# A recurrence with two expert layers: the first three block inverses by halves of the heads, and a later place for some maxima on VectorE

## The diff under test

The first three inverses (EARLY = 3) run each step of a level for the first four pairs of heads and then for the other four. The second share uses banks 5, 6 and 7. The semaphores `p_t`, `e_t`, `p_x`, `e_x`, `p_xt` and `e_xt` go up by one for each share, and steps of those inverses that are not shared raise them by two. For the tiles 2, 3 and 4 of every expert unit but the last, VectorE's maximum with the third product stands behind the mask of the level that follows it, and no longer ahead of it.

```diff
@@ -28,6 +28,7 @@
 TT = NT // PB
 LEVELS = (2, 4, 8, 16, 32)
 NL = len(LEVELS)
+EARLY = 3
 NX = NL + 2
 LAG = 2
 GT = 3
@@ -200,6 +201,25 @@
         CUT_AT += [(2, i) for i in (0, 1, 1, 2, 3, 4, 5, 6, 7, 8, 9, 10)]
         assert len(CUT_AT) == len(PIECES)
 
+
+
+        def shares(g):
+            return (slice(0, NPP // 2), slice(NPP // 2, NPP)) if g < EARLY else (slice(0, NPP),)
+
+
+        SECOND = {P_T: 5, P_X: 6, P_XT: 7}
+
+        def of_share(bk, i):
+            return bk if i == 0 else SECOND[bk]
+
+        def through(n, per):
+
+            return n + min(n, EARLY * per)
+
+        def upto(per, n, g, i):
+
+            return through(n, per) + i + 1
+
         def first(g):
             return g % NCH == 0
 
@@ -209,6 +229,10 @@
         def unit_of(g):
 
             return (g - 1) // 2 - 1 if g % 2 and g >= 3 else None
+
+
+        BEHIND = (2, 3, 4)
+        assert all(PREP[FILLED[m] + 1] == ("t", m) for m in BEHIND)
 
         def ends(g):
 
@@ -482,12 +506,12 @@
         @block.tensor
         def _(pe):
 
-            def tiles(bk, lhs, rhs, n=C, start="each", passes_on=False):
+            def tiles(bk, lhs, rhs, n=C, start="each", passes_on=False, pairs=slice(0, NPP)):
 
                 o, final = pt(bk), None
-                for pp in range(NPP):
+                for pp in range(pairs.start, pairs.stop):
                     for rr in HALF:
-                        fresh = start == "each" or (start == "first" and pp == 0)
+                        fresh = start == "each" or (start == "first" and pp == pairs.start)
                         final = nc.tensor.matmul(o[rr, pp, 0:n], lhs[rr, pp, :], rhs[rr, pp, 0:n], start=fresh,
                                                  stop=not passes_on, skip_group_check=start != "each")
                 return final
@@ -532,26 +556,30 @@
                     final.then_inc(p_n, 1)
                 if kind == "seed":
                     pe.wait_ge(x0_ok, g + 1)
-                    pe.wait_ge(e_x, NX * g)
+                    pe.wait_ge(e_x, through(NX * g, NX))
                     pe.wait_ge(e_yt, g)
-                    tiles(P_X, xt_b, eyes(eye_b), start="first").then_inc(p_x, 1)
-                    tiles(P_XT, eyes(eye_b), xt_b, start="first")
+                    for i, pps in enumerate(shares(g)):
+                        tiles(of_share(P_X, i), xt_b, eyes(eye_b), start="first", pairs=pps).then_inc(p_x, 1)
+                    for i, pps in enumerate(shares(g)):
+                        tiles(of_share(P_XT, i), eyes(eye_b), xt_b, start="first", pairs=pps)
                 if kind == "t":
                     pe.wait_ge(n_ok, g + 1)
-                    pe.wait_ge(e_x, NX * g + 1 + k)
-                    tiles(P_T, n_b, x_b).then_inc(p_t, 1)
+                    for i, pps in enumerate(shares(g)):
+                        pe.wait_ge(e_x, upto(NX, NX * g + k, g, i))
+                        tiles(of_share(P_T, i), n_b, x_b, pairs=pps).then_inc(p_t, 1)
                 if kind == "g":
-                    pe.wait_ge(e_t, NL * g + k + 1)
-                    pe.wait_ge(e_xt, NL * g + k)
-                    if k < NL - 1:
-                        tiles(P_X, xt_b, t_b, start="none").then_inc(p_x, 1)
-                    tiles(P_XT, t_b, xt_b, start="none").then_inc(p_xt, 1)
+                    for i, pps in enumerate(shares(g)):
+                        pe.wait_ge(e_t, upto(NL, NL * g + k, g, i))
+                        pe.wait_ge(e_xt, upto(NL, NL * g + k - 1, g, i) if k else through(NL * g, NL))
+                        if k < NL - 1:
+                            tiles(of_share(P_X, i), xt_b, t_b, start="none", pairs=pps).then_inc(p_x, 1)
+                        tiles(of_share(P_XT, i), t_b, xt_b, start="none", pairs=pps).then_inc(p_xt, 1)
                 if kind == "x0":
-                    pe.wait_ge(e_xt, NL * (g + 1))
-                    tiles(P_X, xt_b, eyes(eye_b), start="first").then_inc(p_x, 1)
+                    pe.wait_ge(e_xt, through(NL * (g + 1), NL))
+                    tiles(P_X, xt_b, eyes(eye_b), start="first").then_inc(p_x, len(shares(g)))
                 if kind == "r":
                     pe.wait_ge(a_ok, g + 1)
-                    pe.wait_ge(e_x, NX * g + NL + 1)
+                    pe.wait_ge(e_x, through(NX * g + NL + 1, NX))
                     tiles(P_T, nf, xf).then_inc(p_r, 1)
                 if kind == "yt":
                     pe.wait_ge(e_r, g + 1)
@@ -561,7 +589,7 @@
                     pe.wait_ge(e_yt, g + 1)
                     tiles(P_X, xt_b, t_b, start="none")
                     tiles(P_X, xt_b, rl_b, start="none")
-                    tiles(P_X, yt_b, t_b, start="none").then_inc(p_x, 1)
+                    tiles(P_X, yt_b, t_b, start="none").then_inc(p_x, len(shares(g)))
                 if kind == "ak":
                     pe.wait_ge(scaled, 2 * g + 2)
                     pe.wait_ge(e_y, g)
@@ -598,7 +626,7 @@
                     final.then_inc(p_z, 1)
                 if kind == "u":
                     pe.wait_ge(e_z, g + 1)
-                    pe.wait_ge(e_x, NX * (g + 1))
+                    pe.wait_ge(e_x, through(NX * (g + 1), NX))
                     pe.wait_ge(e_bt, g + 1)
                     tiles(P_D, zt, xf).then_inc(p_u, 1)
                     crossed(P_C, xf, zt, D).then_inc(p_u, 1)
@@ -705,20 +733,23 @@
                     act.wait_ge(e_n, g + 1)
                     copy(n_b[:, :, :], nf[:, :, :]).then_inc(n_ok, 1)
                 if kind == "seed":
-                    act.wait_ge(p_x, NX * g + 1)
-                    copy(x_b[:, :, :], pt(P_X)).then_inc(e_x, 1)
+                    for i, pps in enumerate(shares(g)):
+                        act.wait_ge(p_x, upto(NX, NX * g, g, i))
+                        copy(x_b[:, pps, :], pt(of_share(P_X, i))[:, pps, :]).then_inc(e_x, 1)
                 if kind == "g":
                     if x < NL - 1:
-                        act.wait_ge(p_x, NX * g + 2 + x)
-                        copy(x_b[:, :, :], pt(P_X)).then_inc(e_x, 1)
-                    act.wait_ge(p_xt, NL * g + x + 1)
-                    copy(xt_b[:, :, :], pt(P_XT)).then_inc(e_xt, 1)
+                        for i, pps in enumerate(shares(g)):
+                            act.wait_ge(p_x, upto(NX, NX * g + 1 + x, g, i))
+                            copy(x_b[:, pps, :], pt(of_share(P_X, i))[:, pps, :]).then_inc(e_x, 1)
+                    for i, pps in enumerate(shares(g)):
+                        act.wait_ge(p_xt, upto(NL, NL * g + x, g, i))
+                        copy(xt_b[:, pps, :], pt(of_share(P_XT, i))[:, pps, :]).then_inc(e_xt, 1)
                 if kind == "yt":
                     act.wait_ge(p_yt, g + 1)
                     copy(yt_b[:, :, :], pt(P_XT)).then_inc(e_yt, 1)
                 if kind in ("x0", "c"):
-                    act.wait_ge(p_x, NX * g + NL + (1 if kind == "x0" else 2))
-                    copy(xf[:, :, :], pt(P_X)).then_inc(e_x, 1)
+                    act.wait_ge(p_x, through(NX * g + NL + (1 if kind == "x0" else 2), NX))
+                    copy(xf[:, :, :], pt(P_X)).then_inc(e_x, len(shares(g)))
                 if kind == "bt":
                     act.wait_ge(p_bt, g + 1)
                     for h in range(2):
@@ -870,8 +901,12 @@
                 if kind == "t":
                     if g == 0:
                         dve.wait_ge(s_const, NC_FIRST + 6 * (x + 1))
-                    dve.wait_ge(p_t, NL * g + x + 1)
-                    nc.vector.tensor_tensor(t_b[:, :, :], pt(P_T), wide(level_mask[x]), ALU.mult).then_inc(e_t, 1)
+                    for i, pps in enumerate(shares(g)):
+                        dve.wait_ge(p_t, upto(NL, NL * g + x, g, i))
+                        nc.vector.tensor_tensor(t_b[:, pps, :], pt(of_share(P_T, i))[:, pps, :], wide(level_mask[x])[:, pps, :],
+                                                ALU.mult).then_inc(e_t, 1)
+                if kind == "t" and x in BEHIND and unit_of(g) is not None:
+                    maximum(unit_of(g), x, 2)
                 if kind == "r":
                     dve.wait_ge(p_r, g + 1)
                     nc.vector.scalar_tensor_tensor(t_b[:, :, :], pt(P_T), -1.0, wide(eye), ALU.mult, ALU.add).then_inc(e_r, 1)
@@ -932,16 +967,19 @@
                     experts(kind, g, *x)
 
             def experts(kind, u, m, j):
-                if kind == "h" and j > 0:
-                    dve.wait_ge((e1c, e1m)[j - 1], u * M1 + m + 1)
-                    dve.wait_ge(p1, u * (3 * M1) + 3 * m + j + 1)
-                    h, o = h_t[:, (u * M1 + m) % HR, :], bank[P_E[(3 * m + j) % 3]][:, 0:NT]
-                    nc.vector.tensor_tensor(h, o, h, ALU.max).then_inc((e1m, e1)[j - 1], 1)
+                if kind == "h" and j > 0 and not (j == 2 and m in BEHIND and u < UNITS - 1):
+                    maximum(u, m, j)
                 if kind == "x2" and m == M1 - 1:
                     for t in range(KT):
                         dve.wait_ge(e2h, u * KT + t + 1)
```

(6 more changed lines are left out.)

## The program it belongs to

```python
for t in range(S):
    kt, vt, rt = (k[:, :, t], v[:, :, t], r[:, :, t])
    wt, at, bt = (w[:, :, t], a[:, :, t], b[:, :, t])
    y[:, :, t] = np.einsum('bhd,bhde->bhe', rt, state)
    Sa = np.einsum('bhde,bhe->bhd', state, at)
    state_decay = state * wt[:, :, None, :] - np.einsum('bhd,bhe->bhde', Sa, bt)
    state = state_decay + np.einsum('bhd,bhe->bhde', vt, kt)
...
h = np.maximum(np.maximum(x @ w1, x @ w2), x @ w3)      # 320 -> 768
x = h @ w_out                                           # 768 -> 320
...
h = x @ w_in                                            # 320 -> 2048
sp = np.where(h > 20.0, h, np.log1p(np.exp(np.minimum(h, 20.0))))
g = h * np.tanh(sp)
return g @ w_out                                        # 2048 -> 320
```

## Where the time went without the edit

| what | before |
|---|---|
| time, median of 3 runs | 1179.68 us (1176.84 to 1180.12) |
| time of the profiled execution | 1179.59 us |
| its span | 1177.4 us |
| TensorE busy over the span | 1135.9 us (96%) |
| VectorE, ScalarE, GpSimd busy | 548.1, 613.1, 624.8 us |
| TensorE busy in 20:40, 40:60, 60:80, 80:100 us | 15.51, 13.91, 15.51, 15.12 us |
| granted clock in the same stretches | 0.57, 0.91, 0.91, 0.83 |
| TensorE busy in 200:600 us | 397.16 us, granted clock 1.00 |
| mask of a level, 128x512 on VectorE (L874) | 120 times, mean 687 ns |
| copy of X, 128x512 on ScalarE (L701) | 120 times, mean 598 ns |
| a 128x256 operation out of a bank on VectorE (L939) | 144 times, mean 423 ns |

### Profiler output for the unedited kernel

How to read it: one execution, slowest core, us unless ns; L and a number is a source line. 1 busy time by engine, 2 the same in 40 slices (tenths; PEclk the granted TensorE clock), 3 DMA queues, 4 the chain that set the end, 5 groups by cost and what they waited for, 6 DMA issues and landing times.

```text
span 1177.4 us, 50439 instructions
## 1 busy us (share of the span) xinstructions
PE 1135.9 (96%) x22388; PEld 1069.0 (91%) x22388; DVE 548.1 (47%) x962; ACT 613.1 (52%) x1492; POOL 624.8 (53%) x703
## 2 busy tenths in 40 slices
PE   6779899999999999999999999999999999999999
PEld 6668899999999999998999999999999999999898
DVE  5666534634544544543553463463454454443120
ACT  2545565455456455455555546536645645545535
POOL 7544755357257247346356445635725734634747
PEclk7889999999999999999999999999999999999999
DMA  5434433134142233333332323313314233221322
GB/s 151 125 103 145 118 92 111 49 104 119 42 118 78 85 101 84 94 90 82 99 97 75 105 62 103 112 47 102 110 53 114 81 87 98 81 56 45 83 59 68
DMA packets 111063, 106.77 MB, mean 91 GB/s; under 512 B 51712, under 2 KB 93952, under 8 KB 110848
## 3 DMA queue, kind: packets, MB, share of 16 engines
q1 hardware_dynamic: 110848, 103.56, 31.0%
HBM read 95.65 MB, written 3.93 MB: 85 GB/s over the span
## 4 chain that ended last, share of the span: by engine, by line
PE 90%; DVE 4%; POOL 2%; ACT 1%; DMA 1%; issue 1%; SPq 0%; DVEq 0%; ACTq 0%; POOLq 0%
PE bank L623 35%; PE bank L491 20%; PE bank L671 15%; PE bank L650 6%; PE bank L508 3%; PE bank L515 3%; PE bank L569 2%; PE bank L531 2%; PE bank L597 2%; PE bank L521 2%; DVE t_b L874 2%; DMA room<-wo 1%; ACT x_b L701 0%; DVE room L939 0%; DMA room<-wi 0%
## 5 line engine op out<-in xcount | busy, mean ns | idle before, releaser
L478 POOL TENSOR_TENSOR wl<-room,wh 128x320 fp32r<-128x320 f32 x264 | 244.2, 928 | 49.4 <-ACT wh L701 46.2
L468 POOL TENSOR_TENSOR gl<-room,gh 128x256 fp32r<-128x256 f32 x192 | 146.4, 764 | 161.0 <-ACT room L800 160.3
L874 DVE TENSOR_TENSOR t_b<-bank,level 128x512 bf16<-128x512 f32 x120 | 82.5, 687 | 238.7 <-PE bank L491 236.5
L474 POOL TENSOR_TENSOR hl<-room,hh 128x256 fp32r<-128x256 f32 x72 | 62.0, 861 | 234.5 <-ACT hh L701 234.5
L701 ACT ACTIVATE wh<-room 128x320 fp32r<-128x320 f32 x264 | 123.9, 470 | 101.0 <-PE bank L671 47.3
L701 ACT ACTIVATE x_b<-bank 128x512 bf16<-128x512 f32 x120 | 71.7, 598 | 145.0 <-PE bank L491 144.2
L800 ACT ACTIVATE gh<-bank 128x256 fp32r<-128x256 f32 x192 | 73.7, 384 | 100.9 <-PE bank L623 100.2
L671 PE MATMUL bank<-wh,gh 128*128 128x320 f32 x384 | 121.9, 317 | 0.0
L623 PE MATMUL bank<-x_hi,w_hi 128*128 128x256 f32 x648 | 117.9, 290 | 1.6 <-DVE x_hi L930 1.4
L671 PE MATMUL bank<-wl,gh 128*128 128x320 f32 x384 | 118.3, 308 | 0.0
L671 PE MATMUL bank<-wh,gl 128*128 128x320 f32 x384 | 118.2, 308 | 0.0
(11 more groups left out here) (124 smaller groups left out, 2618.3 us busy)
## 6 DMA issues: line engine op xcount, KB each, us to landing
room<-wo SPq DMA_DIRECT2D x264, 160.0 KB, 2.2
st<-bk SPq DMA_DIRECT2D x24, 512.0 KB, 4.1
dec<-wdec SPq DMA_DIRECT2D x24, 260.0 KB, 3.9
ak<-a_in SPq DMA_DIRECT2D x48, 128.0 KB, 4.1
r<-rv_in SPq DMA_DIRECT2D x24, 256.0 KB, 2.5
v<-rv_in SPq DMA_DIRECT2D x24, 256.0 KB, 2.9
tv<-vt_in SPq DMA_DIRECT2D x48, 80.0 KB, 2.6
vu<-vt_in SPq DMA_DIRECT2D x48, 80.0 KB, 2.8
```

The source lines that it names most:

```text
L468: pool.tensor_tensor(gl[:, n % M2 % GT, :], gr[:, n % GR, :], gh[:, n % M2 % GT, :], ALU.subtract).then_inc(gl_ok, 1)
L474: pool.tensor_tensor(hl[:, m, :], h_t[:, (u * M1 + m) % HR, :], hh[:, m, :], ALU.subtract).then_inc(hl_ok, 1)
L478: pool.tensor_tensor(wl[:, n % WS, :], wr[:, n % WR, :], wh[:, n % WS, :], ALU.subtract).then_inc(wl_ok, 1)
L874: nc.vector.tensor_tensor(t_b[:, :, :], pt(P_T), wide(level_mask[x]), ALU.mult).then_inc(e_t, 1)
```

## A guess before measuring

TensorE was taken to wait for masks and copies in the first 110 us and to bound the kernel from 140 us on. 1179.7 - 5.2 (three inverses) - 0.8 (moved maximum) = 1173.7 us, range 1168.5 to 1178.5.

## On the chip

New time over old: 0.9951, so close to no change.

| kernel | median us | ratio to before, 95% interval |
|---|---|---|
| before | 1178.12 (1176.32 to 1180.12, 7 runs) | |
| after | 1171.97 (1169.61 to 1174.89, 7 runs) | 0.9951 (0.9935 to 0.9966) |

The change made the kernel about 6 us faster. These are medians of 7 runs, in which before lies 1.6 us under the 1179.68 us (3 runs) that the forecast starts from. The profiled execution after has a span of 1170.3 us (before 1177.4) and a mean granted clock of 0.993 (before 0.982). Of the 7.1 us between these two executions, 5.85 lie before the first product of the experts starts, as the next fences show.

A forecast was written before the change was run, and what follows sets the result against it.

The forecast's parts named there:

- The bound: First 110 us: TensorE works in bursts, waiting for masks or copies; it is the bound only from 140 us on.
- The first inverse: Levels of the first inverse: about 2.1 us instead of 2.91, a gain of 0.8; three levels gain, 2.2 us.
- The second and third: Second and third inverse: 1.5 us gain each, as recurrence steps fill part of the waits and VectorE gets more work.
- The clock: Granted clock, 0.57 between 20 and 40 us, stays low longer, with VectorE and ScalarE late: 1183 us; chance of slower 0.06.
- The moved maximum: Long stretch: the moved maximum delays a mask only where VectorE is behind; 0.8 of 4.3 us of mask waits back.

## Review

### Why the prediction was right in its sum, and where its steps missed

The forecast was 1173.7 us, 6.0 under its base of 1179.7; it took 1171.97, 6.15 under the 1178.12 us of before in the same series. The sum came out right partly by luck: two of its terms were too large, and a gain that it did not count, of the clock, filled their place.

**The bound.** The prediction said that TensorE works in bursts in the first 110 us and that a gain there moves all that follows: right. In the two profiles the first expert product came 5.85 us earlier, and the medians differ by 6.15 us.

**The first inverse, 2.2 us expected from a level of 2.1 in place of 2.91 us.** Right: the level took 2.00 us and the first inverse's levels ended 2.08 us earlier; over all profiles without added products they ended at 27.74 us whole and at 25.49 by halves, 2.3 us apart. (Three levels at the 0.8 us that was worked out are 2.4 us; the sum took 2.2.)

**The second and third, 1.5 us each by shorter levels.** Here the step failed, though the sum didn't. With all three inverses by halves the ratio to before is 0.9951, with the first alone 0.9978 (1171.97 and 1175.27 us), so the other two are worth about 3 us. But most of that isn't in their levels. In two kernels that have the first inverse whole and differ in nothing but the halves of the other two, the levels took 17.76 and 18.23 us whole and 16.98 and 17.71 by halves, 1.3 us together, and the float32 steps behind them, which nobody changed, 10.86 and 10.90 against 9.69 and 9.79 us, 2.3 us together, at a granted clock of 0.88 against 1.00. Over all profiles without added products the estimate is 0.9 us from the levels and 1.6 from the steps behind. What the halves lost there was on VectorE, which is in the chain: its 1.24 us scan came just behind a product of GpSimd (40 ns in the second) and took 2.25 us, in both inverses. With GpSimd's product put behind the scan, the levels fell to 17.11 and 16.68 us, but the time, 1172.67 us over 5 runs, showed nothing of it.

**The clock, which the prediction had only as the way to a slower time.** It went the other way. The mean granted clock was 0.984 over the runs of before and 0.990 after, and a low stretch costs the float32 steps behind an inverse 1 to 2 us (11.91 us with the clock low through most of them against 9.96; 10.86 against 9.69). Over 58 runs of before, those with a mean clock of 0.982 or less took 1180.8 us in the mean, those of 0.986 or more 1177.6: 3.2 us for about 0.006 of clock, so an estimate of 3 us for the change. That is a relation between runs and no test of a cause, and not each rise of the mean clock pays: with all three inverses whole and small products that nobody reads put into TensorE's waits, the clock was 0.989 and the time 1180.18 us, with a 2.00 us gap ahead of the experts and a low stretch on the expert products.

**The moved maximum, 0.8 us.** No gain that can be seen: with it alone the kernel took 1178.13 us, ratio 0.9997 (0.9986 to 1.0008), which doesn't rule out 0.8 us, but TensorE's waits for masks went from 4.3 to 4.0 us only. The prediction itself had the reason, that the maximum (0.42 us) is over before the product behind its own (0.65 us) ends, and should have taken 0.

**The main cause.** It is the halves: three inverses by halves, without the moved maxima, took 1171.31 us, ratio 0.9940 (0.9917 to 0.9963). They act in two ways of about the same size. The levels are shorter, 2.3 us in the first inverse and about 0.9 in the other two, and that is seen in every profile for the first. And the float32 steps behind the inverses run less often at half clock, about 2.4 us by the profiles, an estimate from a few executions. That halves raise the mean clock is shown: with only the second and third inverse by halves it was 0.989 over ten runs, against 0.984 with all whole, and the time 1176.40 us, ratio 0.9977 (0.9963 to 0.9991). That it is the denser work of TensorE that keeps the clock up is not shown: small products alone, in the first inverse, gave a ratio of 0.9990 (0.9979 to 1.0001). Added in the second and third behind a first inverse by halves, they went with 1173.33 us at a clock of 0.989, but in that profile the stretch of these two inverses was no shorter than before (59.2 against 58.4 us). And with the first inverse whole its low clock ended at 37.0 us in one profile and at 27.3 in another, so how much of the 25.8 us after the change is owed to the halves is open.

### What to carry to other kernels

Where TensorE idles in a latency-bound start-up, count the clock as a term of its own: find which steps pay for the lower level (here float32 products most, 311 against 218 ns, bf16 ones 238 against 193). Before taking an equal gain for each repeated stage, look for what else sits in its chain: halves gave 2.3 us in the first inverse, where only the level's own engines took turns, and about 0.9 us in the other two together, where the recurrence's steps and a scan of VectorE stood between. One profile shows one course of the clock: the pair before and after put 1.95 us on the float32 steps behind the first inverse (11.91 to 9.96), but there a kernel as fast as the change (1171.31 us) took 10.98 us and one as slow as before (1178.13 us) 10.92. Compare several profiles, and the mean clock of many runs, before a difference of 0.5% is shared out.

### What the runs showed of the hardware

A scan of VectorE with two inputs from SBUF (1.24 us) and a product of GpSimd (1.2 us) that start within 40 ns don't share: the later one takes 2.21 to 2.25 us, the earlier one its usual time. The Trainium skill says in "SBUF — State Buffer" ("SBUF: two separate sides") that whichever of the two starts first holds their shared port pair for the whole instruction; the traces agree in who waits, with the loser 1.0 us longer, a little less than the winner's 1.2 us. With GpSimd's product 40 ns ahead the scan lost, and with the scan 20 ns ahead the product did.

The same program ran through different courses of the clock: ten runs with only the first inverse by halves had mean clocks from 0.983 to 0.993 and times from 1172.4 to 1180.3 us, and two kernels with the same first inverse came out of its low clock at 37.0 and at 27.3 us.

TensorE stands now and then for 0.5 to 2.0 us with nothing to wait for that the profile shows, at places that differ between kernels: 0.82 us in the second inverse after the change, 2.00 us ahead of the experts with small products added everywhere.
